# First routing inverted group by group inside its row loop, with 64 own columns per group, and its inputs loaded during the transform

## What was changed

- **Groups**: (0, 24), (24, 40), (64, 48), (112, 48), (160, 24) blocks. `ranks` of a group stands two units after the group's last one (three for the last group).
- **Inversion inside the row loop**: each group gets 64 own columns (`NW`). In `places`, nine small steps count how many columns of 128 positions each expert has open in this group and number them 0 to 63 (`whole` to `owner`); the positions of the group are moved to these columns, and `hi` and `lo` are made for the group at once. Then the group's slabs are compared: `at_hi` (DVE, 64 x 2 x 4 = 512 columns), `at_lo` (DVE, 1024 columns), the product of `at_hi` with the block's first row (now POOL), the product with the row in the block (ACT, of `at_hi`), both into one tile `both` of 128 columns; TensorE does 8 products of 128 x 128 into `ppart`. A ring of five buffers. The slabs stand on fixed units of the row loop (`slot`): slabs 0 to 2 at units 7 to 9, 3 to 7 at 12 to 16, 8 to 13 at 18 to 23, the other nine behind it. ACT keeps each group's result (`part`).
- **Final map**: from the total counts DVE makes per group a table `spread` (128 x 208) that says where each of the 64 columns belongs, and five products of `part` and `spread` on TensorE give `pwhere`. The plan is written behind that, all at once.
- **Loads**: all tables (17 now, with `w_gate` and `identity`) are issued by SP at units 42 to 50 of the transform, two a unit, and ten units of rows of the first batch at units 51 to 60, each behind that unit's store. There are ten row buffers for six. Row units 11 to 22 come after the last chunk's stores have landed.
- **Bias and zeros** are computed by POOL: a cast, a scale, two products and a sum of 128 x 1472, then the zeros of `meta`, from the moment the last `times` is done.
- The transform's U, W, A and Z are cut out of one tile `scratch`, whose place the ring takes afterwards.

The core of the diff:

```diff
-    GROUPS = [(0, 48), (48, 48), (96, 48), (144, 32), (176, 8)]
-    LATE = 3
-    RING = 3
+    GROUPS = [(0, 24), (24, 40), (64, 48), (112, 48), (160, 24)]
+    LATE = 2
+    LAG = 2
+    RING = 5
...
+                n = f - (NT - AWAY - XB)
+                if n < 0 and n + N_TABLES // 2 + 1 >= 0:
+                    sp.wait_ge(prod_done, 2 * (NU + tables.x_ends[0]))
+                    for i in range(2 * (n + N_TABLES // 2 + 1), min(2 * (n + N_TABLES // 2 + 1) + 2, N_TABLES)):
+                        tables.load(sp, io, consts, i)
...
+                if 0 <= n < XB:
+                    sp.wait_ge(prod_done, 2 * (NU + tables.x_ends[n]))
+                    tables.load_rows(sp, att, n)
...
+        def match(m):
+
+            j, q = group_of(m), m % RING
+            if m == of_group(j)[0] and j >= 1:
+                pe.wait_ge(parted, j)
+            pe.wait_ge(lo_done, m + 1)
+            pe.wait_ge(first_done, m + 1)
+            pe.wait_ge(row_done, m + 1)
+            for c in range(MG // LANES):
+                for a in range(LANES):
+                    mm = nc.tensor.matmul(ppart, both[q][:, c, :, a], at_lo[q][:, c, :, a],
...
+        for u in range(TURNS):
             if u < NU:
                 turn(u)
             if 1 <= u <= NU:
                 logits(u - 1)
+            for m in match_due(u):
+                match(m)
             for j in due(u):
                 ranks(j)
...
+        def weigh_rows(m):
+
+            q = m % RING
+            act.wait_ge(hi_done, m + 1)
+            if m >= RING:
+                act.wait_ge(matched, m - RING + 1)
+            nc.scalar.activation(both[q][:, :, NW:2 * NW, :], at_hi[q][:], ACT.Copy, scale=row[:, 0:1]
+                                 ).then_inc(row_done, 1)
...
+        def compare(m):
+
+            q = m % RING
+            if m >= RING:
+                dve.wait_ge(matched, m - RING + 1)
+            nc.vector.tensor_tensor(out=at_hi[q][:], in0=counts(NW), in1=lanes(hi, m, NW), op=ALU.is_equal
+                                    ).then_inc(hi_done, 1)
+            nc.vector.tensor_tensor(out=at_lo[q][:], in0=counts(128), in1=lanes(lo, m, 128), op=ALU.is_equal
+                                    ).then_inc(lo_done, 1)
+
+        for j in range(NG):
+            held_back = [m for m in of_group(j - 1) if slot(m) > read(j) + 1] if j >= 1 else []
+            if j >= 1:
+                for m in of_group(j - 1):
+                    if m not in held_back:
+                        compare(m)
             choose(j)
+            for m in held_back:
+                compare(m)
             gates(j)
             places(j)
-
-        j = len(GROUPS) - 1
-        held = run[j][:, :, GROUPS[j][1] - 1]
+        for m in of_group(last):
+            compare(m)
...
+    @block.gpsimd
+    def _(pool):
+        ch = Chain(pool, sem("pool_chain"))
+        pool.wait_ge(fft.prod_done, 2 * fft.NT)
+        pool.wait_ge(const_in, 16 * N_TABLES)
+        ch.step(nc.gpsimd.tensor_copy(mod[:], mod_i[:, :, 0]))
+        ch.settle()
+        ch.step(nc.gpsimd.tensor_scalar(nmod[:], mod[:], -1.0, 1.0, ALU.mult, ALU.add))
+        ch.step(nc.gpsimd.tensor_tensor(out=bias1[:], in0=of_groups(mod[:]), in1=of_experts(brow[:, 1, :], NB),
+                                        op=ALU.mult))
+        ch.settle()
+        ch.step(nc.gpsimd.tensor_tensor(out=bias[:], in0=of_groups(nmod[:]), in1=of_experts(brow[:, 0, :], NB),
+                                        op=ALU.mult))
+        ch.settle()
+        nc.gpsimd.tensor_tensor(out=bias[:], in0=bias[:], in1=bias1[:], op=ALU.add).then_inc(biased, 1)
+        nc.gpsimd.memset(meta[:], 0.0).then_inc(cleared, 1)
         for m in range(NM):
             q = m % RING
+            pool.wait_ge(hi_done, m + 1)
             if m >= RING:
+                pool.wait_ge(matched, m - RING + 1)
+            nc.gpsimd.tensor_tensor(out=both[q][:, :, 0:NW, :], in0=at_hi[q][:],
+                                    in1=first[:, m * MG:(m + 1) * MG].rearrange("p (c a) -> p c a", a=LANES
```

More of the change, by code:

```diff
@@ L153, in __init__ @@
         self.penalty = space.take([128, NB])
-        self.count = space.take([128, TA * TMAX * LANES])
+        self.count = space.take([128, 128 * LANES])
         self.row = space.take([128, 1])
         self.first = space.take([128, NB])
-        self.loaded = ctx.enter_context(nc.semaphore("tables_loaded"))
[L159 to L168, removed]
@@ L171, in attention @@
-def attention(nc, io, att, ctx, block, spec, tables, k):
+        self.column = space.take([128, TA * TMAX])
+        self.local = space.take([128, 1])
+        self.wg = space.take([128, NWG])
+        self.x = [space.take([128, UG, D]) for n in range(XB)]
+        self.x_ends = [-(-(space.at - n * UG * D) // (2 * F4)) for n in reversed(range(XB))]
+        self.loaded = ctx.enter_context(nc.semaphore("tables_loaded"))
+        self.x_in = [ctx.enter_context(nc.semaphore(f"rows_in{n}")) for n in range(XB)]
@@ new lines, in load @@
+    def load(self, sp, io, k, n):
+        dst, src = ((self.valid, io["valid"]), (k.descend, io["descend"]),
+                    (self.mod_i.rearrange("p b w -> p (b w)"), io["modality"]),
+                    (self.brow.rearrange("p m e -> p (m e)"), io["modality_bias"].to_broadcast([128, 2 * NE])),
+                    (k.regions, io["regions"]), (k.origin, io["origin"]), (self.ids, io["ids"]),
+                    (k.before_f, io["before"]), (self.not_after, io["not_after"]),
+                    (self.penalty, io["penalty"]), (self.count, io["count"]), (self.row, io["row"]),
+                    (self.first, io["block"]), (self.column, io["column"]), (self.local, io["local"]),
+                    (k.identity, io["identity"]), (self.wg[:, 0:NE], io["w_gate"]))[n]
+        sp.dma_start(dst, src).then_inc(self.loaded, 16)
@@ L994, in first_routing @@
     run = [flat[:, b * NE:(b + n) * NE].rearrange("p (e b) -> p e b", e=NE) for b, n in GROUPS]
-    place = sb("place", [128, NE, GB])
+    place = late.take([128, NE, GB])
     room = sb("room", [128, NE])
@@ L1255, in places @@
             ch.settle()
+            ends, starts = opened[j % 2], opened[(j + 1) % 2]
+            ch.step(nc.vector.tensor_scalar(whole[:], run[j][:, :, n - 1], 1.0 / 128, -63.5 / 128, ALU.mult, ALU.add))
             nc.vector.tensor_tensor(out=place[:, :, 0:n],
@@ L1332, in _ @@
-        dve.wait_ge(matched, NM)
+        for j in range(NG):
+            nc.vector.tensor_scalar(spread[j][:], column[:], shift[:, j:j + 1], None, ALU.is_equal
+                                    ).then_inc(spread_done, 1)
+        count_rows(nc, ch, k, k.plans[0], counted)
+        count_tiles(nc, ch, k)
+        take_slots(nc, ch, k)
+        match_slots(nc, ch, k)
+        end_slots(nc, ch, k, k.plans[0])
+        dve.wait_ge(counted, 1)
+        ch.step(nc.vector.tensor_copy(k.cursor[:], k.origin[:]))
```

271 lines of the change are left out of this document (150 added, 121 removed).

## The program it belongs to

```python
u = x * v                                   # B=2, S=11456, D=128
y = irfft(rfft(u, 2*S) * rfft(h_filt, 2*S))[:, :S]
x1 = (x * y).reshape(B * S, D)              # h_filt from a small MLP of pos_emb
# first layer of experts (NE = 8, FF = 1024)
logits = x1 @ w_gate + modality_bias[modality_id]
e_idx = argmax(logits, axis=1)
gate_w = softmax(logits)[e_idx]
out[e_idx == e] = gate_w * (relu(x1 @ w1[e]) @ w2[e])
# second layer of experts: the same with a cosine router, on the first one's output
```

## The kernel as it stood

| | us |
|---|---|
| median of 3 runs | 1938.44 (1935.7 to 1938.77) |
| the profiled execution | 1939.1 |
| its span, first to last instruction | 1937.3 |
| PE, DVE, ACT, POOL busy | 1835.5, 1473.1, 1183.2, 905.3 |
| transform ends (last DVE product) | 572.5 |
| row loop and groups | 570.9 to 655.3 |
| inversion | 660.7 to 715.6 |
| experts, both layers | from 716 |

### Its profile

One profiled execution on the slowest core, in us unless ns is written; L12 is line 12 of the kernel. 1 busy time (PEld: TensorE's weight loads), 2 busy tenths in 40 slices (PEclk: granted clock), 3 DMA queues, 4 the chain that ended last, 5 costly groups with the idle time before them and its releaser, 6 DMA issues.

```text
span 1937.3 us, 36600 instructions
## 1 busy us (share of the span) xinstructions
PE 1835.5 (95%) x10045; PEld 1460.6 (75%) x10045; DVE 1473.1 (76%) x3245; ACT 1183.2 (61%) x2454; POOL 905.3 (47%) x876
## 2 busy tenths in 40 slices
PE   8999999999988569999999999997999999999996
PEld 5777767767668557888888888875788888888885
DVE  4757999999983787776777777676677777777775
ACT  1785555555533246777777777775566666666664
POOL 1446545555420007777777777775233333333333
PEclk9999999999989799999999999998999999999998
DMA  2003455555569401111111111134311121121221
GB/s 90 1 4 92 107 124 121 126 120 126 124 134 222 61 30 57 48 48 45 47 48 49 46 47 46 46 67 87 76 44 45 45 64 45 41 87 44 89 62 50
DMA packets 233387, 138.29 MB, mean 71 GB/s; under 512 B 142168, under 2 KB 221090, under 8 KB 233170
## 3 DMA queue, kind: packets, MB, share of 16 engines
q1 hardware_dynamic: 209474, 96.51, 21.5%
q0 software_dynamic: 21952, 39.76, 7.5%
q10 hardware_dynamic: 1872, 0.93, 0.2%
HBM read 96.17 MB, written 43.09 MB: 72 GB/s over the span
## 4 chain that ended last, share of the span: by engine, by line
PE 55%; issue 2%; POOL 2%; DVE 1%; DMA 1%; ACT 0%; POOLq 0%; DVEq 0%; SPq 0%; ACTq 0%
PE moe_po L1390 8%; PE moe_po L1394 8%; PE moe_ph L1390 8%; PE moe_ph L1394 8%; PE moe_po L1391 8%; PE moe_ph L1391 8%; PE moe_pback L1545 2%; PE moe_px L1998 1%; PE moe_pback L2020 1%; PE moe_px L1522 1%; POOL rows L1821 1%; POOL moe_x L1828 1%; DMA moe_x<-attention,moe_at 0%; DMA out<-moe_o,moe_idx 0%; POOL out L2231 0%
## 5 line engine op out<-in xcount | busy, mean ns | idle before, releaser
L2231 POOL DMA_INDIRECT out<-moe_o,moe_idx x196 | 191.7, 978 | 384.5 <-DVE moe_o L2159 336.1
L2149 DVE SCALAR_TENSOR_TENSOR moe_h_lo<-moe_ph,moe_h_hi 128x512 fp32r<-128x512 f32 x384 | 260.1, 689 | 119.4 <-ACT moe_h_hi L2083 112.0
L1390 PE MATMUL moe_ph<-moe_x_hi,moe_w_hi 128*128 128x512 f32 x760 | 308.2, 405 | 2.9 <-DVE moe_w_lo L1703 0.9
L1390 PE MATMUL moe_po<-moe_h_hi,moe_w_hi 128*128 128x512 f32 x760 | 305.9, 403 | 0.0
L1394 PE MATMUL moe_po<-moe_h_lo,moe_w_hi 128*128 128x512 f32 x760 | 298.4, 393 | 4.4 <-DVE moe_h_lo L2149 3.2
L1394 PE MATMUL moe_ph<-moe_x_lo,moe_w_hi 128*128 128x512 f32 x760 | 299.0, 393 | 0.3 <-DVE moe_x_lo L1709 0.3
L2083 ACT ACTIVATE moe_h_hi<-moe_ph 128x512 fp32r<-128x512 f32 x384 | 229.6, 598 | 113.7 <-PE moe_ph L1394 105.5
L1391 PE MATMUL moe_ph<-moe_x_hi,moe_w_lo 128*128 128x512 f32 x760 | 297.9, 392 | 0.0
L1391 PE MATMUL moe_po<-moe_h_hi,moe_w_lo 128*128 128x512 f32 x760 | 296.8, 391 | 0.0
L1720 DVE SCALAR_TENSOR_TENSOR moe_h_lo<-moe_ph,moe_h_hi 128x512 fp32r<-128x512 f32 x376 | 257.1, 689 | 34.4 <-ACT moe_h_hi L1616 28.5
L1616 ACT ACTIVATE moe_h_hi<-moe_ph 128x512 fp32r<-128x512 f32 x376 | 225.1, 604 | 80.9 <-PE moe_ph L1394 66.7
(11 more groups left out here) (233 smaller groups left out, 3277.8 us busy)
## 6 DMA issues: line engine op xcount, KB each, us to landing
moe_x<-rows SPq DMA_DIRECT2D x49, 260.0 KB, 2.9
X<-in_x SPq DMA_DIRECT2D x64, 192.5 KB, 5.3
V<-in_v SPq DMA_DIRECT2D x64, 192.5 KB, 4.2
XF<-in_xf SPq DMA_DIRECT2D x64, 192.5 KB, 2.5
moe_w_raw<-in_moe_w SPq DMA_DIRECT2D x24, 512.0 KB, 3.7
SPEC<-attention SPq DMA_DIRECT2D x23, 512.0 KB, 6.9
attention<-POOLED SPq DMA_DIRECT2D x48, 220.0 KB
rows<-moe_out,moe_r_idx POOLq DMA_INDIRECT x196
```

The lines of the kernel that those rows point to most:

```text
L1390: nc.tensor.matmul(o, hi, m_hi, start=start, stop=False)
L2149: nc.vector.scalar_tensor_tensor(out=h_lo[c][:], in0=ph[c % 4][:], scalar=0.0, in1=h_hi[c][:].bitcast(F32), op0=ALU.max, op1=ALU.subtract) ...
L2231: pool.indirect_dma_start(dst, bass.IndirectOffsetOnAxis(ap=idx[:, a:a + 1].bitcast(U32), axis=0), o[:, a, :], None, bounds_check=last_row ...
```

## On the chip

Faster: a run takes 1.0% less time than it did.

The changed kernel takes **1918.58 us** (median of 4 runs, 1915.14 to 1919.37), the kernel before, run beside it, 1938.61 (4 runs, 1935.70 to 1940.19). The ratio is 0.9897, with a 95% interval of 0.9882 to 0.9912: 20 us faster. The profiled execution of after is the fastest of its four, 1915.14 with a span of 1913.3.

The account below looks back on a forecast made before the run. The prediction took the routing up to the map copy as the bound; transform's end, row loop and tail summed to 689.2 for 715.6, 26.4 us less, so 1912 us, range 1897 to 1928.

Parts of the forecast that it names:

- main forecast: Whole kernel: 1912 us, within 1904 to 1920, given a chance of 0.62.
- What bounds the kernel: Routing up to the map copy, ending at 715.62: nothing of the experts starts before it, so its end sets the time.
- The shared port: Inversion compares: GpSimd's product, 1.2 us, blocks VectorE's two-SBUF-input operations for 1.0, so a slab costs 1.95 us for 2.15.
- rival A: Inversion and transform's end: bf16 operations don't exclude each other, or GpSimd is twice as fast; 1899 us, chance 0.15.
- End of the transform: Last transform units: GpSimd's bias operations stop three VectorE operations, moving the end from 572.55 to 578.4, a loss of 5.9 us.
- The row loop: TensorE's loop: early loads cost 0, no row waits, three stops of 1.8, 2.9 and 3.4 us, fourth group's ranks at 651.6.
- The tail: After the fourth group's ranks: VectorE alone takes 30.5 us, then spread tables, plan and copy 7.1, ending at 689.2.
- The map copy: Copy that ends the routing: at 689.2 instead of 715.6, so 26.4 us earlier.
- Gather, weights and clock behind are as before: Expert stage behind the map copy: nothing changes there, so no time is gained or lost.
- B: Port block plus more latency: loads back up, or late GpSimd products hold TensorE each turn; 1922 to 1928 us, 0.15 with D.
- C: Inversion: GpSimd's product takes some 3.2 to 3.6 us or more, making the kernel slower; 1946 us at 4, chance 0.05.
- D: Inversion: VectorE's order keeps every compare behind the row loop; 1928 us, chance 0.15 together with B.

Follow-up runs that it names:

- beside_product: first_on_vector, with GpSimd also making the same product with `first` into a spare tile that nobody reads: 1921.61 us, 0.9923 of before.
- product_twice: The changed kernel, with GpSimd making each product with `first` two times: 1928.40 us, 0.9958 of before.
- loads_alone: The kernel before, with only its tables and first six units of rows loaded during the transform: 1933.42 us, 0.9997 of before.
- loads_and_stores: loads_alone, with the changed kernel's order of stores and row loads behind the transform: 1933.91 us, 0.9999 of before.
- first_on_vector: The changed kernel, with the inversion's product with `first` made by VectorE instead of GpSimd: 1907.39 us, 0.9854 of before.

## Afterwards

### Why the prediction was right, and where it was off

The forecast was 1912, the result 1918.6: faster, inside the range and inside the main forecast's 1904 to 1920, at its upper end.

- **What bounds the kernel**: right. Nothing of the experts starts before the map copy, and the time follows it.
- **The shared port**: right, and the doubtful point, bf16, is settled by beside_product. Forecast for GpSimd's product was 1.2 us, so 1.0 of stop; the stop is 0.84, and a slab 1.78 for the 1.95 of the sum. The page of the Trainium skill and the f32 rows both gave the right sign; rival A is out.
- **End of the transform**: loss forecast 5.9, measured 22.06 - 15.98 = 6.1. The way there was different. GpSimd's wide operations took 2.7 to 3.6 us with their waits, less than the sum had, so irows started 4.5 us late and not 5.9 (570.25 - 554.51 = 15.74 behind A, for 567.15 - 555.95 = 11.20), and the low clock added 1.5 (3.24 for 1.70). Two errors cancelled, so that the 5.9 came out right is luck.
- **The row loop**: preloads at 0, right. Stops forecast 1.8, 2.9, 3.4, measured 1.65, 2.49, 3.43. Ranks of the fourth group forecast 651.6, measured 652.49, and with the earlier start of this execution (1.4 us) that is 2.3 us longer than in the sum. The term that the sum lacked is the clock behind a stop: behind the second and the third one it is low (0.66 granted in 614 to 619, 0.72 in 637 to 643), and slab, turn and logits take 1.6 us more there each time, 3.2 together. Slabs were not the reason: at full clock one costs TensorE 0.46 us for the 0.55 of the sum, which gives back 1.2 on thirteen. The turn behind the second stop, the next one, and the ranks:

```profile
615.00 1.91 PE L1146 MATMUL ps<-SPEC 128*128 128x128 f32 x8
...
619.31 1.04 PE L1146 MATMUL ps<-SPEC 128*128 128x128 f32 x8
...
652.49 0.32 PE L1170 MATMUL ps<-SPEC 128*128 128x384 bf16 x1
```

- **The tail**: forecast 37.6 from these ranks to the end of the copy, measured 37.4. The eight slabs in it took 1.1 us less than in the sum, the small steps of gates, places and the plan 0.9 more.
- **The map copy**: forecast 26.4 us earlier; between A and M it is 24.3.
- **"Gather, weights and clock behind are as before"**: this step failed, by the 3.0 us up to gather 193. The clock is the first suspect, but the first 1.1 us are not its doing. In the 30 us before the map copy TensorE is at full clock in before (23 of 30 us busy with the old inversion) and at half in after (10.5 busy):

```profile
685.25:715.25 30.00, 23.24 (x225) 19.85 (x224) 28.25 (x41) 15.01 (x14) 0.00 (x0) 1.00 0.00 1
```
```profile
659.54:689.54 30.00, 10.51 (x79) 7.69 (x79) 28.17 (x85) 7.47 (x13) 12.79 (x9) 0.50 0.10 17
```

By the experts' first wide products, 9.70 and 9.71 us behind the first gather, both kernels are at the low clock (most of these products take 0.63 us); the first one at full clock, 0.39 and 0.40 us, comes 15.07 us behind the gather in before and 14.88 in after. What comes late is a load of weights, which ScalarE waits for; in before and in after:

```profile
733.18 1.06 ACT L1598 ACTIVATE moe_w_hi<-moe_w_raw 128x1024 fp32r<-128x1024 f32 x1 [0.18 <-DMA moe_w_raw<-in_moe_w]
```
```profile
708.61 1.06 ACT L1725 ACTIVATE moe_w_hi<-moe_w_raw 128x1024 fp32r<-128x1024 f32 x1 [1.22 <-DMA moe_w_raw<-in_moe_w]
```

That is 16.13 and 17.25 us behind the first gather, and the ninth gather is the same 1.1 us behind (23.80 for 22.68). product_twice and beside_product, with the same clock of 0.50 before the map copy, wait 0.16 and 0.15 us and have it at 22.98 and 22.95. The load was issued no later (11.43 for 11.73 us behind the first gather); why it lands later is open. Another 1.9 us come in small steps over the next 184 gathers; every run with the inversion by group shows them (1.8 to 2.9), and loads_alone and loads_and_stores don't (0.2 less and more), so they belong to the inversion by group or its code. Their cause is open.
- **The rivals**: B's late product was to hold TensorE in each turn, 7 us on top of the block; in after TensorE waits for it at three first slabs alone, 7.6 us where the sum has 8.1. C needed 3.2 to 3.6 us per product, and the hold is 0.84. D: the compares of the first three groups do stand inside the loop.
- The 6.6 us between forecast and result are then 2.1 in the map copy, 3.0 behind it, and 1.5 between traces and medians (21.3 us for 20.0, and a median of before 0.2 higher than the one that the forecast used).

### What to carry to other kernels

Work moved from VectorE to an idle GpSimd is paid on VectorE when both read SBUF and VectorE's operations have two inputs there: here a product of 0.42 us was saved and 0.84 paid. Count the GpSimd time, not zero, or place it beside VectorE's work on PSUM, where it cost VectorE nothing. Rows loaded early gained 10 us with ten buffers to hold them; with six, and the old inversion, they gained 0 to 2, since SP, TensorE and the loads waited for one another in a ring. When a stage behind a change gets slower, compare its waits from its own first instruction on before blaming the clock that it was left with: here both kernels reached its work at the same clock, and a load of weights was late.

### What the hardware showed beyond expectation

- GpSimd's product of 512 bf16 columns is recorded at 1.42 us beside VectorE, but holds it for 0.84 only; part of the record is its own wait for VectorE's running instruction (at 664.18 it has 0.53 us to wait until at_lo ends at 664.71).
- A GpSimd write of 768 f32 columns (0.74 us) costs VectorE nothing, even in a run of its two-input operations.
- A VectorE operation with one SBUF input, a `tensor_scalar` in f32, was stopped too: 0.64 us behind the last GpSimd product of a run in after, 0.18 in first_on_vector, where GpSimd has none.

```profile
672.12 0.64 DVE L1314 TENSOR_SCALAR SPEC<-SPEC 128x24 f32<-128x24 f32 x1
```
```profile
669.62 0.18 DVE L1314 TENSOR_SCALAR SPEC<-SPEC 128x24 f32<-128x24 f32 x1
```

- GpSimd takes 2.73 us for 1472 f32 columns beside VectorE's PSUM work: 1.85 ns a column, less than the 2.4 (1.04 us for 440) of the earlier trace rows.
- The profiled executions reach A at times from 553.75 to 557.54, nearly 4 us apart. The offset is there from the first unit's product on (172.51 and 176.10 in these two), before anything in which these two differ has run.
